# Two layers of a token network: four phases with the hidden layer in DRAM, and seven products for the second matmul too

## The diff under test

The kernel becomes four phases: the first matmul of layer 1 over all blocks, its second matmul over all blocks, then the same for layer 2. The hidden layer is stored to DRAM between the two, 512 KB for a chunk of 256 hidden columns by 512 tokens, and the partial sums are gone. The activation moves from the first matmul to the load of a chunk (`activate`, `swish`). The second matmul is a scheme of 7 products of 256-column matmuls too: GpSimd (VectorE for a few chunks) makes four sums of each loaded chunk, ScalarE rounds the seven quarters and VectorE makes the remainders; `finish_y` puts the products together in three to four additions for each half of a block. Chunks are held in 6 slots. All 8 chunks of a layer's weights stay in SBUF through a phase, and the next phase's take their place one after the other; their operands are rounded and split in the same way, with the sums on GpSimd. In phase 1 the attention is spread over the 16 places of a block; in it x has one set of operands, in phase 3 two. One unit here is 21 matmuls and a chunk takes two.

```diff
-PASSES = 4
-HF = DF // 2
-NF = HF // P
-NPAIR = NF // 2
+NP = DF // (2 * P)
+N1 = 2 * NB * NP
+HALF1 = NB * NP
+Q11, Q12, Q21, Q22, SUM3, SUM2, SUM4 = (i * HB for i in range(7))
...
+PRE = 3
...
+ON_DVE = {1: (0, 1, 2, 3, 4, 5, 68, 69, 70, 71), 3: (0, 1, 2, 3)}
+SLOTS = 6
+
+GROUP_ORDER = [(0, 0), (0, 1), (1, 0), (1, 1)] + [(g, k) for k in range(2, NP - 2) for g in range(2)] \
+    + [(0, NP - 2), (0, NP - 1), (1, NP - 2), (1, NP - 1)]
...
-    part_dram = nc.dram_tensor("partial", (2, NB, NK, P, BLK), fp32, kind="Internal").ap()
+    h_dram = [nc.dram_tensor(f"hidden{i}", (NB, NP, P, 2 * BLK), fp32, kind="Internal").ap() for i in range(2)]
...
+            def store_h(s, p):
+                n = s * NP + p
+                sp.wait_ge(xy_read, n + 1)
+                sp.wait_ge(h_done, n + 1)
+                sp.dma_start(h_dram[s // NB][s % NB, p], h_buf[:, n % 3]).then_inc(h_stored[n % 3], 16)
+
+            def load_g(n):
...
+                if at_ >= SLOTS:
+                    wait_spent(sp, n - SLOTS)
...
+                sp.wait_ge(h_stored[n % 3], 16 * (n // 3 + 1))
+                sp.dma_start(g_raw[slot(n)][:, 0:SUM3], h_dram[n // HALF1][n // NP % NB, n % NP]).then_inc(g_loaded[n % SLOTS], 16)
...
+            def sum_g(n):
+
+                before = sums_before(n, False) - 4
+                b11, b12, b21, b22, t3, t2, t4 = g_quarters(n)
+                if n < HALF1:
+                    pool.wait_ge(g_active, n + 1)
                 else:
+                    pool.wait_ge(g_swished, n - HALF1 + 1)
+                nc.gpsimd.tensor_tensor(t3, b22, b12, ALU.subtract).then_inc(g_pool_summed, 1)
+                pool.wait_ge(g_pool_summed, before + 1)
+                nc.gpsimd.tensor_tensor(b12, b12, b11, ALU.subtract).then_inc(g_pool_summed, 1)
+                pool.wait_ge(g_pool_summed, before + 2)
+                nc.gpsimd.tensor_tensor(t2, b22, b12, ALU.subtract).then_inc(g_pool_summed, 1)
+                pool.wait_ge(g_pool_summed, before + 3)
+                nc.gpsimd.tensor_tensor(t4, b21, t2, ALU.subtract).then_inc(g_pool_summed, 1)
...
-            def unit(s, j, f):
...
-                dst = acc_bank(s, j)[:]
-                cols = slice(f % 2 * BLK, (f % 2 + 1) * BLK)
-                g = [t[:, f // 2, cols] for t in (g_hi, g_lo)]
-                if ps < 2:
-                    w = [t[:, f, j * P:(j + 1) * P] for t in (w2_hi, w2_lo)]
-                    nc.tensor.matmul(dst, w[0], g[0], start=f == 0, stop=False)
-                    nc.tensor.matmul(dst, w[0], g[1], start=False, stop=False)
-                    last = nc.tensor.matmul(dst, w[1], g[0], start=False, stop=f == NF - 1)
-                else:
-                    w = [t[:, f] for t in (w2_hi, w2_lo)]
-                    g = [t[:, j * P:(j + 1) * P] for t in g]
-                    nc.tensor.matmul(dst, g[0], w[0], start=f == 0, stop=False)
-                    nc.tensor.matmul(dst, g[0], w[1], start=False, stop=False)
-                    last = nc.tensor.matmul(dst, g[1], w[0], start=False, stop=f == NF - 1)
-                if f == NF - 1:
...
+            def unit(ss, g, kp):
+
+                n = ss * NP + kp
+                ph = 1 if ss < NB else 3
+                e = 2 * ss + g
+                top, bank_a, bank_b, bank_c = group_banks(ss, g)
+                if g == 0:
+                    pe.wait_ge(g_split, n + 1)
+                    if ss % NB == 0:
+                        pe.wait_ge(w_split, ph * NP + kp + 1)
+
+                def one(dst, w_at, g_at, first):
+
+                    ws = [t[:, kp, w_at:w_at + HB] for t in (w_hi, w_lo)]
+                    gs = [t[:, g_at:g_at + HB] for t in (g_hi[slot(n)], g_lo[slot(n)])]
+                    if ph == 1:
+                        (s_hi, s_lo), (m_hi, m_lo) = [t[:, g * P:(g + 1) * P] for t in ws], gs
+                    else:
+                        (s_hi, s_lo), (m_hi, m_lo) = [t[:, g * P:(g + 1) * P] for t in gs], ws
+                    start, stop = first and kp == 0, kp == NP - 1
+                    nc.tensor.matmul(dst, s_hi, m_hi, start=start, stop=False, skip_group_check=True)
+                    nc.tensor.matmul(dst, s_hi, m_lo, start=False, stop=False, skip_group_check=True)
+                    return nc.tensor.matmul(dst, s_lo, m_hi, start=False, stop=stop, skip_group_check=True)
+
...
+                last = one(top[:, :HB], Q11, Q11, True)
+                if kp == NP - 1:
                     last.then_inc(acc_done, 1)
+                if kp == 0:
+                    bank_free(1)
+                one(bank_a[:, :HB], Q21, Q21, True)
+                last = one(bank_a[:, HB:], SUM2, SUM2, False)
+                if kp == NP - 1:
+                    last.then_inc(acc_done, 1)
+                if kp == 0:
+                    bank_free(3)
+                five, seven = (Q12, Q12), (SUM3, SUM3)
+                three, four = (SUM4, Q22), (Q22, SUM4)
+                one(bank_b[:, :HB], *(five if ph == 1 else seven), True)
+                last = one(bank_b[:, HB:], *(seven if ph == 1 else five), False)
+                if kp == NP - 1:
+                    last.then_inc(acc_done, 1)
+                if kp == 0:
+                    bank_free(4)
+                one(bank_c[:, :HB], *(three if ph == 1 else four), True)
+                last = one(bank_c[:, HB:], *(four if ph == 1 else three), False)
+                if kp == NP - 1:
+                    last.then_inc(acc_done, 1)
+                elif g == 1:
+                    last.then_inc(g_spent, 1)
...
+            def swish(n):
+
+                dve.wait_ge(g_active, n + 1)
+                raw = g_raw[slot(n)][:, 0:SUM3]
+                nc.vector.scalar_tensor_tensor(raw, g_relu[slot(n)][:], 1.0, raw, ALU.min, ALU.mult).then_inc(g_swished, 1)
...
+            def finish_y(ss, g):
+
+                e = 2 * ss + g
+                y = y_out[:, g]
+                _, bank_a, bank_b, bank_c = [bank[:].rearrange("p (a n) -> p a n", a=2) for bank in group_banks(ss, g)]
+                dve.wait_ge(y_begun, e + 1)
+                dve.wait_ge(acc_done, 4 * e + 2)
+                nc.vector.tensor_tensor(y[:, 0:4:3], bank_a, y[:, 1:2].to_broadcast([P, 2, HB]), ALU.add).then_inc(acc_read, 1)
+                dve.wait_ge(acc_read, 4 * e + 1)
+                dve.wait_ge(acc_done, 4 * e + 3)
+                nc.vector.tensor_tensor(y[:, 1:3], bank_b, y[:, 3:4].to_broadcast([P, 2, HB]), ALU.add).then_inc(acc_read, 1)
+                five, third = (0, 2) if ss < NB else (1, 1)
+                dve.wait_ge(acc_read, 4 * e + 2)
+                nc.vector.tensor_tensor(y[:, 3], bank_b[:, five], y[:, third], ALU.add).then_inc(acc_read, 1)
+                dve.wait_ge(acc_read, 4 * e + 3)
+                dve.wait_ge(acc_done, 4 * e + 4)
+                nc.vector.tensor_tensor(y[:, 1:3], bank_c, y[:, 1:3], ALU.add).then_inc(acc_read, 1)
...
+            def second_matmul(layer):
+                base = layer * HALF1
+                for i in range(PRE, HALF1):
+                    prepare_g(base + i)
+                    if i > PRE:
+                        split_g(base + i - 1)
+                    if PRE < i <= PRE + 3:
+                        split_w(2 * layer + 1, i + 1)
+                    if i >= 10 and i % NP in (2, 3):
+                        finish_y(layer * NB + (i - 10) // NP, i % NP - 2)
+                    if layer == 0 and i == HALF1 - 1:
+                        split_w(2, 0)
+                split_g(base + HALF1 - 1)
...
+            attend_first()
+            for s in range(NB):
+                first_matmul(s)
+            for ss in range(NB):
+                for g, kp in GROUP_ORDER:
+                    unit(ss, g, kp)
+            for s in range(NB, 2 * NB):
+                first_matmul(s)
+            for ss in range(NB, 2 * NB):
+                for g, kp in GROUP_ORDER:
+                    unit(ss, g, kp)
 
```

More of the change, by code:

```diff
@@ new lines, in plan @@
+def plan():
+    table = {}
+    for place, kind in ((2, "exp"), (3, "norm"), (4, "pt"), (5, "pv")):
+        table.setdefault(place, []).append((kind, FIRST))
+    for b in range(1, B):
+        kt, starts, (s, e, t, v) = first_places(b)
+        table.setdefault(kt, []).append(("kt", b))
+        for c, q in enumerate(starts):
+            for at, kind in ((q, "qt"), (q + s, "s"), (q + e, "exp"), (q + e, "norm"), (q + t, "pt"), (q + v, "pv")):
+                table.setdefault(at, []).append((kind, b * CT + c))
+    order = ("exp", "norm", "s", "kt", "qt", "pt", "pv")
+    return {place: sorted(es, key=lambda e: order.index(e[0])) for place, es in table.items()}
@@ L132 @@
[L132 to L146, removed]
+    counts, before = [0] * 4, {}
+    for place in sorted(PLAN):
+        for e in PLAN[place]:
+            for bank in banks_of(e):
+                before[e[0], e[1], bank] = counts[bank]
+                counts[bank] += 1
+    return before, counts
+BEFORE, USED = bank_uses()
@@ L514, in _ @@
-            for i in range(2):
```

(247 more changed lines are left out.)

1006 lines of the change are left out of this document (384 added, 622 removed).

## The program it belongs to

```python
# q, k, v: (8, 8, 576, 64); w_in: (512, 2048); w_out: (2048, 512), twice
def _attn_ref(q, k, v):
    k_p = k.reshape(B, H, Sp, pool, D).mean(axis=3)
    v_p = v.reshape(B, H, Sp, pool, D).mean(axis=3)
    scores = scale * np.matmul(q, k_p.transpose(0, 1, 3, 2))
    scores = scores - np.max(scores, axis=-1, keepdims=True)
    attn = np.exp(scores)
    attn = attn / (np.sum(attn, axis=-1, keepdims=True) + 1e-09)
    return np.matmul(attn, v_p)
def _moe_ref(x, w_in, w_out):
    h = x @ w_in
    g = h * (1.0 / (1.0 + np.exp(-h)))
    return g @ w_out
def _moe2_ref(x, w_in, w_out):
    h = x @ w_in
    relu6 = np.clip(h + 3.0, 0.0, 6.0)
    g = h * relu6 / 6.0
    return g @ w_out
# x: (4608, 512), the attention's output; out = _moe2_ref(_moe_ref(x, ...), ...)
```

## The kernel as it stood

| | before |
|---|---|
| time, median of 3 (us) | 1692.16 (1691.59 to 1693.19) |
| span of the profiled execution (us) | 1691.8 |
| TensorE busy | 1672.3 us, 99%, 11361 matmuls |
| weight loads of TensorE | 1504.0 us, 89%, 11361 |
| VectorE busy | 1051.9 us, 62% |
| ScalarE busy | 726.3 us, 43% |
| GpSimd busy | 336.8 us, 20% |
| DMA | 145.86 MB, mean 86 GB/s |

### Its profile

The page is one execution under the profiler, slowest core; times in us unless marked ns, Lnnn a source line. Parts: engine busy times, 40 slices in busy tenths (PEclk is TensorE's granted clock), DMA queues, the critical chain, the costliest instruction groups (busy, mean ns, idle before and its releaser), DMA issues. The chain is left out here.

```text
span 1691.8 us, 28004 instructions
## 1 busy us (share of the span) xinstructions
PE 1672.3 (99%) x11361; PEld 1504.0 (89%) x11361; DVE 1051.9 (62%) x1581; ACT 726.3 (43%) x1182; POOL 336.8 (20%) x431
## 2 busy tenths in 40 slices
PE   8899999999999999999999999999999999999999
PEld 7888988898899999999999899999999999999998
DVE  8856656755646755555557755555557866666664
ACT  4555555555544433333334433443344533333332
POOL 6755534643105300000005300000005300000000
PEclk9899999999999999999999999999999999999999
DMA  8343333443212322222223311111112422222221
GB/s 219 81 117 103 108 109 105 118 115 103 71 44 97 131 75 78 79 75 75 78 78 107 104 53 51 52 54 52 51 53 86 138 79 78 76 77 78 78 69 56
DMA packets 129024, 145.86 MB, mean 86 GB/s; under 512 B 47488, under 2 KB 73088, under 8 KB 128896
## 3 DMA queue, kind: packets, MB, share of 16 engines
q1 hardware_dynamic: 79152, 127.95, 23.1%
q10 hardware_dynamic: 49744, 16.13, 3.8%
HBM read 96.86 MB, written 47.19 MB: 85 GB/s over the span
## 5 line engine op out<-in xcount | busy, mean ns | idle before, releaser
L1240 DVE TENSOR_TENSOR g_lo<-g_raw,g_hi 128x1024 fp32r<-128x1024 f32 x144 | 188.7, 1313 | 11.6 <-ACT g_raw L932 11.6
L920 ACT COPY x_sum<-xy 128x256 f32<-128x256 f32 x144 | 52.6, 366 | 294.8 <-PE xy L626 294.8
L624 PE MATMUL xy<-xr_hi,w1r_hi 128*128 128x256 f32 x576 | 166.5, 289 | 6.6 <-DVE w1s_lo L1344 3.2
L1207 DVE TENSOR_TENSOR x_sum<-xy,x_sum 128x256 f32<-128x256 f32 x144 | 60.7, 421 | 171.0 <-ACT x_sum L920 171.0
L625 PE MATMUL xy<-xr_lo,w1r_hi 128*128 128x256 f32 x576 | 163.9, 285 | 0.0
L626 PE MATMUL xy<-xr_hi,w1r_lo 128*128 128x256 f32 x576 | 163.8, 284 | 0.0
L709 PE MATMUL acc<-g_hi,w_hi 128*128 128x512 f32 x400 | 163.2, 408 | 0.0
L1231 DVE TENSOR_TENSOR g_raw<-zw,x_sum 128x512 f32<-128x512 f32 x144 | 99.1, 689 | 96.4 <-PE zw L626 96.3
L710 PE MATMUL acc<-g_lo,w_hi 128*128 128x512 f32 x400 | 156.8, 392 | 0.0
L711 PE MATMUL acc<-g_hi,w_lo 128*128 128x512 f32 x400 | 156.6, 391 | 0.0
L529 POOL TENSOR_TENSOR w_sum<-w_raw 128x256 f32<-128x256 f32 x13 | 12.5, 962 | 707.4 <-DMA w_raw<-in_moe_w_in_dram 706.7
(11 more groups left out here) (216 smaller groups left out, 4855.3 us busy)
## 6 DMA issues: line engine op xcount, KB each, us to landing
partial<-y_stage SPq DMA_DIRECT2D x72, 256.0 KB, 2.0
y_part<-partial SPq DMA_DIRECT2D x18, 1024.0 KB, 6.0
x_raw<-first_layer_t SPq DMA_DIRECT2D x18, 1024.0 KB, 8.0
x_raw<-attended_t SPq DMA_DIRECT2D x10, 1024.0 KB, 8.1
first_layer_t<-y_stage SPq DMA_DIRECT2D x36, 256.0 KB, 2.0
out_dram<-y_stage SPq DMA_DIRECT2D x36, 256.0 KB, 2.0
w_raw<-in_moe_w_in_dram SPq DMA_DIRECT2D x16, 512.0 KB, 4.5
kv_stage<-in_v_dram SPq DMA_DIRECT2D x56, 144.0 KB
```

What stands on the lines that cost most here:

```text
L624: nc.tensor.matmul(dst, s_hi[i], m_hi[i], start=first and i == 0, stop=False, skip_group_check=True)
L1240: nc.vector.tensor_tensor(g_lo[:, p], g_raw[:, p % 2], g_hi[:, p].bitcast(fp32), ALU.subtract)\
```

## Timing with the edit

New time over old: 1.0439, so slower.

| | before | after |
|---|---|---|
| time, median of 4 (us) | 1692.68 (1691.59 to 1695.40) | 1767.34 (1765.84 to 1768.97) |
| ratio, 95% interval | 1 | 1.0439 (1.0424 to 1.0454) |
| profiled span (us) | 1691.8 | 1766.4 |
| matmuls | 11361 | 13953 |
| TensorE busy (us) | 1672.3 | 1660.5 |

The account below looks back on a forecast made before the run. TensorE was taken to bound the kernel, by the number and spacing of its matmuls: 1692.2 - 57.6 = 1634.6 us, plus some 8 us of stalls, gave 1643 us, range 1633 to 1664.

Parts of the forecast that it names:

- 8 us of stalls: First phase's rounding and splitting of the next block's x, plus weight reloads through GpSimd at three phase changes: some 8 us together.
- TensorE's own sum: Second matmuls: 3456 instructions of 512 columns, 783 us, become 6048 of 256, 726 us; TensorE falls from 1692.2 to 1634.6 us.
- The step that failed: Middle-layer chunk: VectorE 4.2 us and GpSimd 4.0 us both stay under TensorE's 5.0 us, GpSimd narrowly.
- The price of 1.0 us for a sum: GpSimd makes four sums per middle-layer chunk, 4 x 1.0 = 4.0 us.
- The rival of the prediction: GpSimd's four dependent sums take 1.4 us each, 5.6 us in about 130 chunks: 78 us more, near 1715 us; slower 0.08.
- x, which the prediction had named: First phase: next block's x has only two last chunks, about 4 us, for rounding and splitting while VectorE serves the attention.

## Afterwards

### Why the prediction was wrong

The prediction was 1643 us, from 1634.6 us of TensorE's work and 8 us of stalls; measured were 1767.3 us, slower than the kernel before instead of faster.

**TensorE's own sum was right for the second matmuls.** Forecast was that the 6048 matmuls of 256 columns start 0.120 us apart and replace 3456 at 0.227 us, 57.6 us less. In the second matmul of layer 1, in its steady part, 419 start in 50 us, 0.119 us each. When GpSimd's sums were left out of layer 2, the same held there.

**The step that failed: VectorE and GpSimd were added up each for itself.** For a chunk of the hidden layer TensorE needs 5.0 us; the prediction had 4.2 us for VectorE and 4.0 us for GpSimd beside it and concluded that both fit. Alone both are even cheaper than that: 2.02 + 1.22 + 0.62 = 3.9 us for VectorE, 4 sums 0.82 us apart, 3.3 us, for GpSimd. But they don't work freely beside each other. A GpSimd sum of 128x256 takes 0.74 us alone, and 2.4 us when it falls on VectorE's remainders (2.0 us), since it ends 0.6 us behind them; VectorE's gate takes 1.22 us alone and 1.63 us with GpSimd at work. In layer 1 one long VectorE instruction per chunk meets the sums, they take 4.64 us together, and a chunk still fits into 5.01 us. In layer 2 the gate is a second one, GpSimd also waits for it, and a chunk takes 5.88 us. The price of 1.0 us for a sum was the mean of a group of the kernel before, whose 13 instructions took from 0.73 to 1.61 us; why they differ was not asked.

**The main cause of the slowdown is this interference in the second matmul of layer 2, about 68 us.** With GpSimd's sums left out there and TensorE's work unchanged, the kernel took 1699.35 us instead of 1767.34. With all those sums moved to VectorE, an engine that was busy already, it took 1740.2 us, 27 us less than with the help of GpSimd. With the gate cut to 8 of 1024 columns, so that the sums meet one long VectorE instruction a chunk instead of two, it took 1715.7 us. (The kernels without the sums and with the cut gate were timed once each.) That the order of VectorE's work or a late evacuation of PSUM sets the pace isn't so: the gate one chunk ahead gave 1759.3 us, 8 us less, with GpSimd's mean sum grown to 1.39 us; the evacuation one chunk earlier gave 1767.8 us, with the waits moved to the operands. That the sums would fit without the interference is worked out (3.3 us against 5.0) and not run by itself.

The Trainium skill states this in "SBUF — State Buffer", section "Who interferes with whom": a VectorE instruction with two SBUF inputs contends with a GpSimd instruction that reads SBUF, and one that has only one SBUF input (outside the 2-port modes) does not. The traces agree with both halves: the remainders and the gate have two SBUF inputs and give 0.74 us or 2.4 us for the same sum, and the additions of the output, one input from PSUM, take 0.69 us for 512 columns with GpSimd at work as well as without. By the "exclusive lock" of this page of the Trainium skill, and by its section "Summary: rules for kernel authors", the one that issues second waits until the other's instruction is finished. The sum that starts 0.22 us behind VectorE's remainders and ends 0.60 us after them is in line with it.

**The rival of the prediction was nearly this, with the wrong size and place.** It said that four sums take 1.4 us each beside a busy VectorE, 5.6 us a chunk in about 130 chunks, 1715 us, and "slower" was given 8%. Measured were 1.2 us a sum and 5.88 us a chunk, as the two engines also wait for each other's results, but only in the 68 chunks of layer 2 whose sums GpSimd makes. Its 1715 us owe something to luck: nearly twice the chunks, at 0.6 us more each instead of 0.9.

**The second step that missed: 8 us for stalls.** Without the interference in layer 2 the kernel still takes 1699 us, 65 us over TensorE's sum. This part is read from the traces and was not taken apart by runs. By the pages of that kernel and of the one before, TensorE is busy 1637.3 us of a span of 1697.6 us, 60.3 us not busy against 19.5 us: 41 us more. And 1637.3 us are 22.6 us over the 1672.3 - 57.6 = 1614.7 us that its matmuls should fill. The clock can account for these: its mean was 0.978 against 0.994, (0.994 - 0.978) x 1697.6 = 27 us. In the kernel after, the largest single stop is the change of layers:

```profile
PE att L670 <- DVE y_out L1348: 14.1, 1, 14.1
```

The prediction had 8 us for all the stalls, the changes of phase among them. The chain of waits ahead of it is GpSimd's sums of the weights and of x, then rounding, remainders and, last in VectorE's order, the output of the last block. Some of those sums are stretched in the same way (rows of the chain: start us, duration us):

```profile
919.26 2.41 POOL w_raw L550
...
934.43 0.75 POOL w_raw L550
```

The first matmul of layer 1 adds stops in its first blocks, where TensorE waits 7.0 us for the weights' remainders and 9.4 us for the attention in the stretch from 30 to 460 us, and not at all for x, which the prediction had named. Before the change, the second matmul of each step lay between; that it gave room for both is likely, not tested. TensorE's granted clock up to 200 us is 0.80, 0.90, 0.93 and 0.93 in windows of 50 us, against 0.90, 0.93, 1.00 and 1.00 before. How much of this is due to the new order of the weights and how much to the stops themselves stays open.

In all, against the 1634.6 us: not busy 105.9 - 19.5 = 86 us, busy but slower 1660.5 - 1614.7 = 46 us, together the 132 us by which the kernel is late. The granted clock accounts for the 46 us: (0.994 - 0.968) x 1766 = 46 us.

### What to carry to other kernels

When work is spread over VectorE and GpSimd, add up GpSimd's instructions that read SBUF and VectorE's with two SBUF inputs as if they ran on one engine, and compare that sum with the bottleneck's time; two sums that fit one by one prove nothing. Here it gives 4 x 0.74 + 2.02 = 4.98 us in layer 1, which just fits into 5.01, and 1.22 us more for the gate, 6.2 us, in layer 2, which does not. Measured were 5.88 us, and 5.73 us with the gate ahead, so it is a bound on the high side. A group with an odd mean (a GpSimd sum of 1.8 us in layer 2, of 2.2 us in layer 1) is worth a look at its single instructions, which here take 0.74 us, 2.4 us or, behind the shorter gate, 1.6 us. And a wait that the bottleneck names at the end of a block can be a late supply that only shows there: move the named work earlier, and if the wait moves too, it was not the cause.

### What the runs showed of the hardware

The prediction did not reckon with it that a GpSimd instruction loses the whole rest of VectorE's instruction and not a share of the bandwidth: 0.74 us alone, 2.4 us behind 2.0 us of VectorE. VectorE loses too, and small instructions most in proportion: its gate over 8 columns took 0.16 us where no sum was in its way and 0.65 us where one was, that one from 1507.91 to 1508.65 us. Here are both, from the kernel with the cut gate:

```profile
1503.50 0.16 DVE L1302 SCALAR_TENSOR_TENSOR g_raw<-g_relu,g_raw 128x8 f32<-128x8 f32 x1
...
1508.02 0.65 DVE L1302 SCALAR_TENSOR_TENSOR g_raw<-g_relu,g_raw 128x8 f32<-128x8 f32 x1
```

```profile
1664.00:1670.00 6.00, 2.90 (x23) 2.52 (x21) 5.32 (x3) 3.31 (x4) 4.76 (x3) 1.00 0.29 89
1670.00:1676.00 6.00, 5.21 (x29) 4.98 (x30) 5.57 (x7) 3.01 (x3) 4.25 (x5) 0.72 0.43 125
1676.00:1682.00 6.00, 6.00 (x51) 5.95 (x50) 5.54 (x7) 2.74 (x2) 4.27 (x5) 1.00 0.50 160
```
